# State rows of the experts: first weights as the stationary operand in place of the rows, and no transposes

### Which function is being tuned?

```python
# 4 batches, 8 heads, 512 tokens and 32 state rows a batch, head size 64
scores  = scale * x @ state.T;   a  = softmax(scores);   xread = a @ state
scores2 = scale * state @ x.T;   a2 = softmax(scores2);  sread = a2 @ x
x = concat([xread, sread])       # 4 x (512 + 32) = 2176 rows of 512
h = x @ w_in;  x = (h - tanh(h)) @ w_out                 # dense layer, 2048 hidden
P = sinkhorn(softmax-like(x @ w_gate))                   # 8 experts, 8 rounds
for e in range(8):
    h = np.maximum(x @ w1[e], 0.0)                       # 512 -> 1024
    out += P[:, e:e + 1] * (h @ w2[e])                   # 1024 -> 512
```

### What was edited?

`state_up` now holds a 128x128 block of the first weights stationary and streams the 128 state rows, which gives the hidden values already transposed: 24 matmuls of 128 columns in place of 12 of 256. The two transposes and the relu on ACT ahead of them are gone; relu is now part of the split. Four other edits come with it: in the dense layer DVE adds the state rows' outputs after the first unit of the first batch (unit 4) in place of the second; the state tile for the attention has no zeros and arrives in one transfer ahead of the others, with each head's score matmul on its own 64 rows; the slices of `m_piece` follow the new layout; and DVE's split of block XS3 comes a little later in the one window that has it.

```diff
-        hs_f = sb("state_hidden", [P, 2 * P])
-        hsT = sb("state_hidden_T", [P, 2, 2, 2, P], f32r)
+        hsT = sb("state_hidden", [P, 2, 2, 2, P], f32r)
...
-        sT = sb("sT", [P, B // 2, KT, P])
+        sT = sb("sT", [P, B, KT, NS])
...
+            sp.dma_start(sT[:], sT_d).then_inc(s_sT_in, 16)
             load_xT_group(0, 0)
-            sp.wait_ge(s_zero, 1)
-            for hp in range(2):
-                for q in range(2):
-                    to = sT[hp * D:(hp + 1) * D].rearrange("p b k n -> p (b k) n")[:, :, states_of(q, hp)]
-                    sp.dma_start(to, sT_d[hp, q]).then_inc(s_sT_in, 16)
...
-                if states:
-                    act.wait_ge(s_su, n + 1)
-                    nc.scalar.activation(hs_f[:], stpsum[:, 0:2 * P], ACT.Relu).then_inc(s_srelu, 1)
...
                 if states:
-                    act.wait_ge(s_stt, n + 1)
-                    nc.scalar.copy(hsT[:, g % 2, 0], stpsum[:, 0:2 * P].rearrange("p (f n) -> p f n", f=2)).then_inc(s_shi, 1)
+                    act.wait_ge(s_su, n + 1)
+                    nc.scalar.activation(hsT[:, g % 2, 0], stpsum[:, 0:2 * P].rearrange("p (f n) -> p f n", f=2),
+                                         ACT.Relu).then_inc(s_shi, 1)
...
-            v.memset(sT[:], 0.0).then_inc(s_zero, 1)
...
-                    if j >= 1 and s == 1:
+                    if j >= 1 and s == (0 if j == 1 else 1):
                         dense_sum(hb, j - 1)
...
-                    v.tensor_tensor(hsT[:, g % 2, 1], stpsum[:, 0:2 * P].rearrange("p (f n) -> p f n", f=2),
-                                    hsT[:, g % 2, 0].bitcast(f32), ALU.subtract).then_inc(s_shs, 1)
-                split_block(XS3)
+                    v.scalar_tensor_tensor(hsT[:, g % 2, 1],
+                                           stpsum[:, 0:2 * P].rearrange("p (f n) -> p f n", f=2), 0.0,
+                                           hsT[:, g % 2, 0].bitcast(f32), ALU.max, ALU.subtract).then_inc(s_shs, 1)
...
                 for kp in range(2 * g, 2 * g + 2):
-                    at = pair_first(b, kp)
-                    both = slice(b % 2 * 2 * NS, (b % 2 + 1) * 2 * NS)
-                    last = mm(sT_ps[i % 2][at:at + 2 * NS, :], sT[:, b // 2, kp, both],
-                              xT[:, b % 2, kp, :], start=True, stop=True)
+                    for h in range(2):
+                        rows, at = slice(h * D, (h + 1) * D), head_first(b, kp, h)
+                        last = mm(sT_ps[i % 2][at:at + NS, :], sT[rows, b, kp, :], xT[rows, b % 2, kp, :],
+                                  start=True, stop=True)
...
-                for k in range(KT):
-                    b = slice(W11, W12 + 1) if k < 2 else slice(W21, W22 + 1, W22 - W21)
-                    wh, wl = (e1w[r][:, part, b, k % 2 * P:(k % 2 + 1) * P] for part in range(2))
-                    out = stpsum[:, 0:2 * P].rearrange("p (f n) -> p f n", f=2)
-                    mm(out, xsh[:, k, :], wh, start=(k == 0), stop=False)
-                    mm(out, xsh[:, k, :], wl, start=False, stop=False)
-                    last = mm(out, xsl[:, k, :], wh, start=False, stop=(k == KT - 1))
+                for f in range(2):
+                    out = stpsum[:, f * P:(f + 1) * P]
+                    for k in range(KT):
+                        w = (W11, W12, W21, W22)[k // 2 * 2 + f]
+                        wh, wl = (e1w[r][:, part, w, k % 2 * P:(k % 2 + 1) * P] for part in range(2))
+                        mm(out, wh, xsh[:, k, :], start=(k == 0), stop=False)
+                        mm(out, wh, xsl[:, k, :], start=False, stop=False)
+                        last = mm(out, wl, xsh[:, k, :], start=False, stop=(k == KT - 1))
                 last.then_inc(s_su, 1)
-
-            def state_turn(e, g):
-
-                pe.wait_ge(s_srelu, PAIRS * e + g + 1)
-                for j in range(2):
-                    at = slice(j * P, (j + 1) * P)
-                    last = nc.tensor.transpose(stpsum[:, at], hs_f[:, at], ident[:])
-                last.then_inc(s_stt, 1)
```

More of the change, by code:

```diff
@@ L210, in build @@
         s_sT_in = sem("state_T_loaded")
-        s_zero = sem("zeros_written")
         s_zid = sem("identity_zeroed")
@@ L289, in build @@
         s_su = sem("state_rows_hidden_ready")
-        s_srelu = sem("state_rows_relu_ready")
-        s_stt = sem("state_rows_transposed")
         s_shi = sem("state_rows_hidden_hi_ready")
@@ L328, in head_first @@
             return pair_first(b, kp) + (h + b) % 2 * NS
-        def states_of(b, h):
-            at = b % 2 * 2 * NS + (h + b) % 2 * NS
-            return slice(at, at + NS)
         def m_count(hb, bp, g):
@@ L1170, in window @@
                     gate_step(n, 2)
+                split_block(XS3)
                 y(6)
@@ L1289, in m_piece @@
                             at = head_first(q, kp, h)
-                            last = mm(mpsum[q][at:at + NS, :], sT[rows, bp, kp, states_of(q, h)],
+                            last = mm(mpsum[q][at:at + NS, :], sT[rows, 2 * bp + q, kp, :],
                                       st1[rows, 0:HF, kp, :], start=True, stop=True)
                 last.then_inc(s_m, 1)
-            pe.wait_ge(s_sT_in, 4 * 16)
+            pe.wait_ge(s_sT_in, 16)
             pe.wait_ge(s_ident, 1)
@@ L1545, in window @@
                 y(3)
-                if states:
-                    state_turn(e, g)
                 gates(n, 1 if isinstance(n, int) and (n, 1) in ROUND_OF else 0)
@@ L1609 @@
     x6 = x.reshape(B, KT, 2, ST, P, D)
-    s6 = state.reshape(B // 2, 2, KT, 2, NS, D)
     w1 = inputs["moe_w_in"].reshape(DM, DENSE, FB).transpose(1, 0, 2)
@@ L1620 @@
         "xn": x6.transpose(0, 4, 3, 1, 2, 5).reshape(B, P, ST, DM),
-        "sT": s6.transpose(3, 1, 5, 0, 2, 4).reshape(2, 2, D, B // 2 * KT, NS),
+        "sT": state.reshape(B, KT, 2, NS, D).transpose(2, 4, 0, 1, 3).reshape(P, B, KT, NS),
         "w1": w1.reshape(DENSE, KT, P, F, P).transpose(0, 3, 2, 1, 4).reshape(DH, HF, P, KT, P),
```

### Where does the old version spend its time?

The page is one execution under the profiler, slowest core; times in us unless marked ns, Lnnn a source line. Parts: engine busy times, 40 slices in busy tenths (PEclk is TensorE's granted clock), DMA queues, the critical chain, the costliest instruction groups (busy, mean ns, idle before and its releaser), DMA issues.

```text
span 1783.6 us, 23750 instructions
## 1 busy us (share of the span) xinstructions
PE 1765.4 (99%) x8393; PEld 1446.7 (81%) x8393; DVE 1134.9 (64%) x1596; ACT 554.2 (31%) x854; POOL 739.9 (41%) x430
## 2 busy tenths in 40 slices
PE   8999999999999999999999999999999999999999
PEld 5787777778888888888888888888888888888887
DVE  6555545647876666665556667766666666767665
ACT  5433333532222222222222224222322223322231
POOL 3200000834444444444444456554554555545541
PEclk9999999999999999999999999999999999999999
DMA  6101020001111111011111110311111111111111
GB/s 242 48 1 48 0 83 1 1 25 48 48 48 48 48 37 46 35 47 47 47 47 47 47 47 35 109 51 48 48 47 59 59 47 47 47 55 62 47 47 59
DMA packets 28654, 89.26 MB, mean 50 GB/s; under 512 B 5184, under 2 KB 5184, under 8 KB 27840
## 3 DMA queue, kind: packets, MB, share of 16 engines
q1 hardware_dynamic: 28608, 88.63, 14.2%
HBM read 84.16 MB, written 4.46 MB: 50 GB/s over the span
## 4 chain that ended last, share of the span: by engine, by line
PE 97%; DVE 1%; ACT 1%; issue 0%; DMA 0%; POOL 0%; SPq 0%; DVEq 0%; POOLq 0%
PE bank L1403 13%; PE bank L1405 13%; PE bank L1404 13%; PE bank L1387 11%; PE bank L1388 11%; PE bank L1389 11%; PE bank L1349 3%; PE bank L1351 3%; PE bank L1350 3%; PE bank L1333 2%; PE bank L1335 1%; PE bank L1334 1%; PE bank L1422 1%; PE bank L1322 1%; PE bank L1421 1%; PE bank L1420 1%
## 5 line engine op out<-in xcount | busy, mean ns | idle before, releaser
L1089 DVE SCALAR_TENSOR_TENSOR yacc<-bank,gate_now,yacc 128x512 f32<-128x512 f32 x500 | 375.0, 751 | 250.1 <-PE bank L1405 249.2
L511 POOL TENSOR_TENSOR experts_w_even<-experts_w_even_whole,experts_w_even 128x1024 fp32r<-128x1024 f32 x96 | 232.0, 2417 | 252.5 <-ACT experts_w_even L778 213.2
L511 POOL TENSOR_TENSOR experts_w_odd<-experts_w_odd_whole,experts_w_odd 128x1024 fp32r<-128x1024 f32 x96 | 230.7, 2403 | 220.5 <-ACT experts_w_odd L778 170.4
L792 ACT ACTIVATE experts_hidden<-experts_hidden_whole 128x512 fp32r<-128x512 f32 x192 | 121.5, 633 | 541.9 <-DVE experts_hidden_whole L1149 287.0
L511 POOL TENSOR_TENSOR experts_w_even_whole<-experts_w_even_whole 128x256 f32<-128x256 f32 (+1 forms) x96 | 102.5, 1068 | 343.7 <-DMA experts_w_even_whole<-e 331.1
L1115 DVE SCALAR_TENSOR_TENSOR experts_hidden<-experts_hidden_whole,experts_hidden 128x512 fp32r<-128x512 f32 x192 | 233.6, 1217 | 0.7 <-ACT experts_hidden L792 0.7
L1403 PE MATMUL bank<-experts_w_even,experts_hidden 128*128 128x512 f32 x512 | 199.6, 390 | 1.2 <-DVE yacc L1089 1.2
L1403 PE MATMUL bank<-experts_w_odd,experts_hidden 128*128 128x512 f32 x512 | 199.4, 390 | 0.1
L1405 PE MATMUL bank<-experts_w_odd,experts_hidden 128*128 128x512 f32 x512 | 199.2, 389 | 0.0
L1405 PE MATMUL bank<-experts_w_even,experts_hidden 128*128 128x512 f32 x512 | 199.2, 389 | 0.0
L1404 PE MATMUL bank<-experts_w_even,experts_hidden 128*128 128x512 f32 x512 | 199.2, 389 | 0.0
(11 more groups left out here) (164 smaller groups left out, 3048.2 us busy)
## 6 DMA issues: line engine op xcount, KB each, us to landing
experts_w_even_whole<-e SPq DMA_DIRECT2D x64, 512.0 KB, 3.2
experts_w_odd_whole<-e SPq DMA_DIRECT2D x64, 512.0 KB, 3.2
st<-w SPq DMA_DIRECT2D x32, 256.0 KB, 4.5
xT<-xT SPq DMA_DIRECT2D x8, 512.0 KB, 7.4
xn<-xn SPq DMA_DIRECT2D x4, 1024.0 KB, 5.9
out<-yacc SPq DMA_DIRECT2D x9, 256.0 KB, 2.0
out<-yacc SPq DMA_DIRECT2D x2, 1024.0 KB, 5.4
sT<-sT SPq DMA_DIRECT2D x4, 64.0 KB, 2.7
```

The source lines that it names most:

```text
L511: return nc.gpsimd.tensor_tensor(out, a, b, ALU.subtract)
L792: nc.scalar.activation(hidden(g, i, j, 0), src, ACT.Relu).then_inc(s_hi, 1)
L1089: last = v.scalar_tensor_tensor(yacc[:, t], src[:], gcur[:, i:i + 1], yacc[:, t], ALU.mult, ALU.add)
```

### What were the times without the change?

| what | value |
|---|---|
| time, median of 3 runs | 1785.08 us (1784.77 to 1785.24) |
| profiled execution, its own time | 1785.41 us |
| profiled execution, span | 1783.6 us |
| TensorE matmul (PE) busy | 1765.4 us, 99% of the span, 8393 instructions |
| TensorE weight load (PEld) busy | 1446.7 us, 81% |
| VectorE (DVE) busy | 1134.9 us, 64% |
| GpSimd (POOL) busy | 739.9 us, 41% |
| ScalarE (ACT) busy | 554.2 us, 31% |
| chain that ended last, by engine | PE 97%, DVE 1%, ACT 1% |
| granted TensorE clock | 1.0 |

### What happened to the run time?

The kernel now needs 1.4% more time.

The changed kernel takes 1810.9 us (1809.67 to 1811.68, 4 runs) against 1784.92 us before (4 runs on the same chip): ratio 1.0144, 95% interval 1.0129 to 1.0159. It is 26.0 us slower. The span of the profiled execution grew by 26.3 us, from 1783.6 to 1809.9 us.

What follows compares the result with a forecast made beforehand. The prediction took TensorE, busy for 99% of the span, to bound the kernel. Its terms summed as 1785 + 33 (windows) - 5.5 (start and dense layer) = about 1812 us, range 1777 to 1818, with a 0.70 chance of slower.

Steps and rivals of the forecast that it cites:

- TensorE bounds the kernel, and what DVE and ACT are spared is worth nothing: Whole kernel: TensorE busy 99% of the span; DVE (64%) and ACT (31%) have slack, so dropping ACT's relu gains nothing itself.
- A short matmul has a floor of about 0.113 us, the weight load's own time: State rows' up product: each 128-column matmul costs its weight load's time; 24 x 0.113 = 2.7 us a window, 87 us.
- Loss in the windows, 33 us: 32 expert windows: 53.4 us of matmuls and transposes taken out, 87 us of short matmuls put in.
- The score matmuls, split by head, cost about the same: Attention: score matmuls split by head run side by side, at about the same cost.
- The strongest way to the other side, loads hidden behind each other, 1779 us: Up product: matmuls cost only their columns, 1.7 us a window, as much as removed; 1779 us; chance of faster 0.25.
- Short matmuls of this type lose their single pass and cost twice the floor, about 1890 us: Up product: third way, short matmuls at twice the floor, about 1890 us; held unlikely, no chance of its own given.
- 2.5 us at the start: Kernel start: gain of about 2.5 us where TensorE waited 6.7 us for state transfers that stood behind the zeroing.
- 3 us from the earlier state sum: Dense layer: gain of about 3 of the 3.9 us its outputs waited for DVE's state sum, now a unit earlier.

### Why was the prediction right?

The kernel became slower by 26 us (1784.9 to 1810.9 us); 1812 us was forecast. The main cause: TensorE holds one operand of a matmul still (stationary) and streams the columns of the other past it. A matmul with 128 stationary columns can't follow another faster than such a weight load takes, 0.11 us, so streaming 128 columns costs 0.11 us and not the 0.06 us of the columns. The change turned 12 matmuls of 256 columns, whose loads were hidden (0.12 us each, 1.44 us a window), into 24 of 128 columns that are held up by the loads (2.69 us a window). The two transposes that went gave back only 0.23 us. That is 1.02 us more in each of 32 windows on an engine that is busy for 99% of the span, and in the traces the windows follow each other at 24.41 us in place of 23.39 us: 33 us, less 6.5 us that the small edits gave. The new state path alone, on the kernel before, made it 33.3 us slower (1818.3 us); the small edits alone made it 6.5 us faster (1778.5 us).

Point by point:

- *TensorE bounds the kernel, and what DVE and ACT are spared is worth nothing.* Right. ACT lost 15 us of work and DVE 8 us, and the time followed TensorE. The order of DVE's work was worth something all the same (last point).
- *A short matmul has a floor of about 0.113 us, the weight load's own time.* Right in size and in cause. It was read from sixteen plain-float matmuls of 64 columns in the kernel before. These are in fact eight matmuls, which show as two records each, with a load for each record; the price of 0.115 us is that of a record with its load. What was forecast, float32r matmuls, show as one record each, so the figure could be carried over. With 64 in place of 128 streamed columns (64 state rows left out) the distance between starts stayed at 0.11 us and the time at 1810.2 us; with 64 in place of 128 stationary columns (half of the hidden values left out) it fell to 0.06 us and the time to 1772.7 us. The Trainium skill ("TensorE: Matmul & The Clock Gate", section "LDWEIGHTS (loading the stationary operand)") gives a load as its columns divided by 1.2, in ns; for 128 columns that makes an estimate of 107 ns. By that rule, the trace agrees: 0.11 us at 128 columns, and no more than 0.06 us at 64. The same page, in "Back-to-back issue gap", gives about 81 ns a matmul at 128 columns with its load; here it is 0.11 us, and the measurement decides.
- *Loss in the windows, 33 us.* Right: 31.2 us between the first up product and the end in the traces, after 1.5 us that another edit saved in the same stretch.
- *The score matmuls, split by head, cost about the same.* Right: with the edit of the state tile and the score matmuls alone, those of the first unit take 0.87 us from first to last start, and 0.91 us before.
- *The strongest way to the other side, loads hidden behind each other, 1779 us.* Shut out for both orders tried. Even with one short matmul behind each long one, loads of 128 columns do not run further ahead than one: a pair of a long and a short matmul cost 0.34 us, 0.23 and 0.11, and the time was 1812.0 us.
- *Short matmuls of this type lose their single pass and cost twice the floor, about 1890 us.* Shut out: the 24 matmuls of a window show as 24 records, 0.11 us apart; half the streamed columns changed nothing, and half the stationary columns halved the cost. By the forecast's own terms twice the floor would have made about 1900 us and not 1890.
- *2.5 us at the start.* Too large. The first score matmul started 0.96 us earlier in the trace of the changed kernel, since it then waited for the first tokens. With the state tile and the score matmuls changed alone the kernel gained 1.2 us (0.9983 to 1.0001 as a ratio).
- *3 us from the earlier state sum.* Too small: alone it gave 4.4 us (1780.6 us; 0.9965 to 0.9985). The forecast took the idle time in the list of waits, which fell by 3.1 us. That list counts from the end of one record to the next start, and records overlap: at one such wait it says 0.80 us, while the starts lie 0.97 us further apart than usual and the matmul behind takes another 0.08 us. In the traces the dense layer took 4.2 us less.
- *Not in the sum: the later split of a block on DVE.* TensorE had one wait of 1.2 us for an output addition that stood behind a split of 2.49 us on DVE; with the split alone moved the wait was gone and the kernel took 1783.7 us, 1.5 us less. In the traces the stretch behind the last up product took 685.6 us in place of 687.0 us.

Of the last three, the first was 1.3 us too large, the second 1.4 us too small, and the third, 1.5 us, was missing. They cancel in part, by luck, so the total was nearer than its parts. And the range, 1777 to 1818 us, also held the rival at 1779 us: that the time fell inside says little; the side and the measured spacing say that the mechanism was the right one.

### What carries over to other kernels?

When choosing which operand is stationary, count for each matmul the larger of its streamed columns' time and its weight load (0.11 us for 128 columns of four bytes here): with 128 streamed columns the load is what is paid, with 256 (0.12 us) it was hidden; sizes between were not tried. Saving two transposes, 0.23 us together, does not pay for doubling the number of loads. If a product must be turned round, put what shares a stationary block side by side and stream it in one matmul: 8 matmuls of 256 and 8 of 128 columns cost 1.84 us where 24 of 128 cost 2.69 us, though that run left out the adding of the low part. When pricing a wait on TensorE, take the distance between the starts around it, not the idle time of the list. Time the small edits of a bundle apart from the large one: here the kernel with the small edits and the old product is the one to keep, at 1778.5 us.

### What did the runs show of the hardware that was not expected?

- A load of 128 columns starts at the earliest together with the matmul before its own; in the traces of the kernel before, the changed one and the one with short and long matmuls by turns, none starts sooner (loads of 32 or 64 columns do). A short matmul behind a long one takes 0.06 us (0.03 us for 64 streamed columns), but a long matmul behind that short one then takes 0.28 us and not 0.23 us, so the load is paid one matmul later. Looked at alone, the short matmul seems free of it.
- Two transposes of 128 columns cost 0.23 us together, as much as two matmuls of 128 columns of the product. They were no special cost that was worth removing at the price of more loads.
- A plain-float matmul shows as two records with a load each, 0.11 us a record at 64 and at 128 streamed columns; a float32r matmul and a transpose show as one.
- The order of the three transfers at the start moved the time by 0.5 us at most, and no reason is shown. With all state rows (256 KB) ahead of the first tokens the first score matmul started between 5.63 and 6.18 us in seven traces, with 64 KB ahead at 6.23 and 6.44 us in two.
